# Late gate rows, weighing of v and the last tail of a three-stage kernel, rearranged

## The edit

GpSimd weighs v of a tile before it fades the state. The stabiliser scan of chunks 2 to 5, one instruction of 512 columns in unit 3, becomes four scans of 128 columns, in units 0, 0, 1 and 3. The load of the scanned rows moves from unit 4 to 5 of SyncE's list, the late differences (GpSimd) and the mask rows of the late chunks (ScalarE) from unit 5 to 6, the turning of the late gates (TensorE) and the copy of their columns (VectorE) from unit 9 to 8. In unit 3 the sum of squares follows the tanh of the next unit. The last 64 result rows are multiplied, added and stored in two halves of 256 columns.

```diff
--- before.py
+++ after.py
@@ -67,7 +67,8 @@
 LATE = GATES * (CH - C2)
 GROUPS = B * 2
 EARLY = 8
-G2 = (3, 5, 6, 6, 7)
+SCAN_AT = (0, 0, 1, 3)
+G2 = (4, 6, 6, 6, 7)
 WARM = (12, 0, 2, 1, 0, 14, 4, 4, 0, 0)
 
 
@@ -216,7 +217,8 @@
         st_ps = bank[7]
         xt_ps = lambda t, m: (bank[1], bank[0], bank[5])[m][:, 0:P] if t == 1 else bank[7 if t else 4][:, P * m:P * m + P]
         cols_ps = lambda p: bank[7][:, H * DV + (2 * GATES if p == 1 else 0):]
-        last_ps = bank[5]
+        last_ps = bank[5:7]
+        half_of = lambda k: slice(TB // 2 * k, TB // 2 * k + TB // 2)
         fill_ps = lambda early: bank[7] if early else bank[2]
 
 
...
@@ -330,10 +332,22 @@
 
             def store(n):
 
-                for m, (src, s, count) in enumerate(((y_out[0][:], out0_ready, n + 1), (y_out[1][:], *((out1_ready, n + 1) if n < B1 - B0 - 1 else (out1_last, 1))),
-                                                     (y_tail[0:R], tail_done, B0 + n + 1))):
-                    sp.wait_ge(s, count)
-                    sp.dma_start(outT[P * m:P * m + src.shape[0], bass.ts(n, TB)], src).then_inc(y_stored, 16)
+                last = n == B1 - B0 - 1
+                for m in range(2):
+                    if m == 0:
+                        sp.wait_ge(out0_ready, n + 1)
+                    elif last:
+                        sp.wait_ge(out1_last, 1)
+                    else:
+                        sp.wait_ge(out1_ready, n + 1)
+                    sp.dma_start(outT[P * m:P * m + P, bass.ts(n, TB)], y_out[m][:]).then_inc(y_stored, 16)
+                if not last:
+                    sp.wait_ge(tail_done, B0 + n + 1)
+                    sp.dma_start(outT[2 * P:DM, bass.ts(n, TB)], y_tail[0:R]).then_inc(y_stored, 16)
+                    return
+                for k in range(2):
+                    sp.wait_ge(tail_done, B0 + n + 1 + k)
+                    sp.dma_start(outT[2 * P:DM, bass.ts(2 * n + k, TB // 2)], y_tail[0:R, half_of(k)]).then_inc(y_stored, 16)
 
             sp.dma_start(fi_row[:, :, 0], fi_first).then_inc(gates_in, 16)
             load_qk(0)
@@ -391,7 +405,7 @@
                     load_gate(TURN_AT[u] + 2)
             for n in range(B1 - B0):
                 store(n)
-            sp.wait_ge(y_stored, 16 * 3 * (B1 - B0))
+            sp.wait_ge(y_stored, 16 * (3 * (B1 - B0) + 1))
 
 
         @block.gpsimd
@@ -494,8 +508,8 @@
                         pool.wait_ge(cols_done, 2)
                     if t == 2 * B:
                         pool.wait_ge(cols_done, 3)
+                    weigh_v(t)
                     fade_state(t)
-                    weigh_v(t)
 
 
         @block.scalar
@@ -686,7 +700,7 @@
 
             def squares_later(u):
 
-                return u + 1 in SCORE_AT and u + 1 not in ENDS
+                return u == 3 or u + 1 in SCORE_AT and u + 1 not in ENDS
 
             mask_rows(0, 1)
             mask_columns(0)
@@ -786,6 +800,16 @@
                                              flat(m_row)[:, a - 1:a] if p else LOWEST,
                                              ALU.add, ALU.max).then_inc(m_done, 1)
 
+            def late_stabiliser(c):
+
+                part = lambda x: x[:, c]
+                if c == C2:
+                    dve.wait_ge(m_done, 2)
+                else:
+                    dve.wait_ge(m_part, c - C2)
+                nc.vector.tensor_tensor_scan(part(m_row), part(f_row), part(i_row), m_row[:, c - 1, L - 1:L],
+                                             ALU.add, ALU.max).then_inc(m_done if c == CH - 1 else m_part, 1)
+
             def first_logs():
 
                 dve.wait_ge(m_done, 1)
@@ -1074,8 +1098,10 @@
                 dve.wait_ge(y_stored, 16 * 3 * (B1 - B0 - 1))
                 nc.vector.tensor_tensor(y_tail[0:R], y_ps[2][0:R], swap[0:R], ALU.add).then_inc(tail_part, 1)
                 dve.wait_ge(tail_part, 1)
-                dve.wait_ge(out_done, UNITS)
-                nc.vector.tensor_tensor(y_tail[0:R], last_ps[0:R], y_tail[0:R], ALU.add).then_inc(tail_done, 1)
+                for k in range(2):
+                    dve.wait_ge(out_done, UNITS + k)
+                    nc.vector.tensor_tensor(y_tail[0:R, half_of(k)], last_ps[k][0:R, 0:TB // 2], y_tail[0:R, half_of(k)],
+                                            ALU.add).then_inc(tail_done, 1)
 
             def early_scale(t):
 
@@ -1154,15 +1180,16 @@
                     rest_wo(n)
                 if u in OUT_AT and u < SPLIT:
                     normalise(OUT_AT[u])
-                if u == G2[0]:
-                    stabiliser(2)
+                for c in range(C2, CH):
+                    if u == SCAN_AT[c - C2]:
+                        late_stabiliser(c)
                 if u == G2[2]:
                     late_sums()
                 if u == G2[3]:
                     late_rests()
                 if u == G2[4]:
                     late_decays()
-                if u == 9:
+                if u == 8:
                     take_columns(2)
                 if u in ENDS:
                     e = ENDS.index(u)
@@ -1431,9 +1458,10 @@
                         pe.wait_ge(lo_done, u + 1)
                     pe.matmul(y_ps[m][:], w_hi, lo, start=False, stop=True).then_inc(bank_done[m], 1)
 
-                for i, (part, x) in enumerate(((w[:, 2 * P:DM + R], hi), (w[:, DM:DM + P], hi), (w[:, 2 * P:DM + R], lo))):
-                    mm = pe.matmul(last_ps[:], part, x, start=i == 0, stop=i == 2)
-                mm.then_inc(out_done, 1)
+                for k in range(2):
+                    for i, (part, x) in enumerate(((w[:, 2 * P:DM + R], hi), (w[:, DM:DM + P], hi), (w[:, 2 * P:DM + R], lo))):
+                        mm = pe.matmul(last_ps[k][:, 0:TB // 2], part, x[:, half_of(k)], start=i == 0, stop=i == 2)
+                    mm.then_inc(out_done, 1)
 
             pe.wait_ge(setup_pool, 1)
             keep_clock_up(WARM[0], True)
```

More of the change, by code:

```diff
@@ L259, in build @@
             sem(n) for n in ("gv_rounded", "gv_ready", "wo_rounded", "wo_ready"))
-        yhi_done, swap_done, tail_done, y_moved, out0_ready, out1_ready, out1_last, tail_part = (
-            sem(n) for n in ("yhi_done", "swap_done", "tail_done", "y_moved", "out0_ready", "out1_ready", "out1_last", "tail_part"))
+        yhi_done, swap_done, tail_done, y_moved, out0_ready, out1_ready, out1_last, tail_part, m_part = (
+            sem(n) for n in ("yhi_done", "swap_done", "tail_done", "y_moved", "out0_ready", "out1_ready", "out1_last", "tail_part", "m_part"))
         block = ctx.enter_context(nc.Block())
```

## What the kernel has to compute

```python
q, k, v: (2, 8, 768, 40); i_gate, f_gate: (2, 8, 768); o_gate: (2, 8, 768, 40)
for t in range(S):
    m_new = np.maximum(f_gate[:, :, t] + m, i_gate[:, :, t])
    f_stab = np.exp(f_gate[:, :, t] + m - m_new)
    i_stab = np.exp(i_gate[:, :, t] - m_new)
    m = m_new
    C = f_stab[:, :, None, None] * C + i_stab[:, :, None, None] * np.einsum('bhd,bhe->bhde', vt, kt)
    n = f_stab[:, :, None] * n + i_stab[:, :, None] * kt
    h_tilde = np.einsum('bhde,bhe->bhd', C, qt)
    nq = np.einsum('bhd,bhd->bh', n, qt)[:, :, None]
    y[:, :, t] = 1.0 / (1.0 + np.exp(-o_gate[:, :, t])) * h_tilde / np.maximum(np.abs(nq), 1.0)
x = y as (1536 tokens, 320)
xn = x / np.sqrt(np.mean(x * x, axis=-1, keepdims=True) + 1e-06) * rms_g
g = xn @ w_gate;  x = (g * sigmoid(g) * (xn @ w_val)) @ w_out        # d_ff 1536
return (sigmoid(x @ w2_gate) * (x @ w2_val)) @ w2_out               # d_ff 1536
```

## Where the time went without the edit

| what | value |
|---|---|
| time, median of 3 runs (lowest to highest) | 470.62 us (470.47 to 474.57) |
| profiled execution: time, span | 470.63 us, 468.8 us |
| PE busy (matmuls) | 457.6 us, 98% |
| DVE busy | 225.5 us, 48% |
| ACT busy | 184.9 us, 39% |
| POOL busy | 27.0 us, 6% |
| granted TensorE clock, mean | 0.999 |

### Its profile

One profiled execution on the slowest core, in us unless ns is written; L12 is line 12 of the kernel. 1 busy time (PEld: TensorE's weight loads), 2 busy tenths in 40 slices (PEclk: granted clock), 3 DMA queues, 4 the chain that ended last, 5 costly groups with the idle time before them and its releaser, 6 DMA issues.

```text
span 468.8 us, 7881 instructions
## 1 busy us (share of the span) xinstructions
PE 457.6 (98%) x3064; PEld 377.5 (81%) x3064; DVE 225.5 (48%) x447; ACT 184.9 (39%) x379; POOL 27.0 (6%) x59
## 2 busy tenths in 40 slices
PE   7899899999999999999999999999999999999997
PEld 4588888878888887888888888888888888888885
DVE  5988657776566453645455552222322222322222
ACT  6755545543543432454454552222322222322222
POOL 4311101101010000000000000000000000000000
PEclk9999999999999999999999999999999999999999
DMA  7664035630201300002322200000000000100001
GB/s 211 193 208 127 24 98 174 197 91 15 72 22 38 124 2 0 2 0 95 97 96 95 83 0 0 2 0 1 25 31 1 0 1 0 57 1 0 1 0 57
DMA packets 15757, 26.30 MB, mean 56 GB/s; under 512 B 2248, under 2 KB 10664, under 8 KB 15720
## 3 DMA queue, kind: packets, MB, share of 16 engines
q1 hardware_dynamic: 15496, 25.68, 17.9%
q10 hardware_dynamic: 224, 0.12, 0.1%
HBM read 23.55 MB, written 1.97 MB: 54 GB/s over the span
## 4 chain that ended last, share of the span: by engine, by line
PE 85%; issue 6%; DVE 5%; ACT 1%; POOL 1%; DMA 1%; SPq 0%; DVEq 0%; POOLq 0%; ACTq 0%
PE bank L1346 50%; PE bank L1408 7%; PE bank L1409 6%; PE bank L1410 6%; PE bank L1416 3%; PE bank L1417 3%; PE pair L1286 2%; PE pair L1263 1%; PE bank L1353 1%; PE pair L1300 1%; PE pair L1252 1%; PE bank L1318 1%; DVE gv_split L1012 1%; PE bank L1333 1%; DMA fi_row<-fi_first 1%
## 5 line engine op out<-in xcount | busy, mean ns | idle before, releaser
L1346 PE MATMUL bank<-x_hi,gv_split 128*128 128x512 f32 (+1 forms) x780 | 236.8, 374 | 2.3 <-DVE hid L1028 1.8
L1346 PEld LDWEIGHTS bank<-x_hi,gv_split 128*128 128x128 f32 x780 | 143.1, 188 | 29.1 <-issue 3.3
L1346 PE MATMUL bank<-x_lo,gv_split 128*128 128x512 f32 (+1 forms) x436 | 161.4, 373 | 0.0
L1041 DVE TENSOR_TENSOR hid<-hid,bank 128x512 f32<-128x512 f32 x48 | 33.0, 687 | 132.4 <-PE bank L1346 132.4
L611 ACT ACTIVATE hid_hi<-hid 128x512 fp32r<-128x512 f32 (+1 forms) x78 | 46.6, 598 | 121.4 <-DVE hid L1041 90.5
L1346 PEld LDWEIGHTS bank<-x_lo,gv_split 128*128 128x128 f32 x436 | 82.0, 188 | 14.2
L604 ACT ACTIVATE hid<-bank 128x512 f32<-128x512 f32 (+1 forms) x78 | 43.9, 562 | 118.0 <-PE bank L1346 87.3
L1048 DVE TENSOR_TENSOR hid_lo<-hid,hid_hi 128x512 fp32r<-128x512 f32 (+1 forms) x78 | 51.3, 658 | 42.7 <-ACT hid_hi L611 42.7
L1408 PE MATMUL bank<-hid_hi,wo_split 128*128 128x512 f32 (+1 forms) x154 | 59.7, 388 | 0.0
L1410 PE MATMUL bank<-hid_hi,wo_split 128*128 128x512 f32 (+1 forms) x154 | 57.5, 373 | 0.0
L1409 PE MATMUL bank<-hid_lo,wo_split 128*128 128x512 f32 (+1 forms) x154 | 57.5, 373 | 0.0
(11 more groups left out here) (164 smaller groups left out, 354.9 us busy)
## 6 DMA issues: line engine op xcount, KB each, us to landing
gv_raw<-wgv SPq DMA_DIRECT2D x24, 384.0 KB, 3.1
qk_tile<-qk SPq DMA_DIRECT2D x24, 160.0 KB
wo_raw<-wo SPq DMA_DIRECT2D x24, 160.0 KB, 3.2
v_sb<-v SPq DMA_DIRECT2D x12, 168.0 KB, 4.3
gate<-og SPq DMA_DIRECT2D x12, 160.0 KB, 3.7
k_sb<-k SPq DMA_DIRECT2D x10, 160.0 KB, 4.5
outT<-y_out SPq DMA_DIRECT2D x6, 256.0 KB, 2.0
outT<-y_tail SPq DMA_DIRECT2D x3, 128.0 KB, 2.3
```

The costliest lines, as they stand in the source:

```text
L1041: ins = nc.vector.tensor_tensor(h, h, v_ps[:, 0:size], ALU.mult)
L1346: mm = pe.matmul(ps[:, 0:size], lhs, rhs, start=(i == 0), stop=whole and i == len(passes) - 1)
```

## Timing with the edit

Change in run time: -0.46%.

The changed kernel takes 469.40 us (median of 21 runs, 469.30 to 470.65), the kernel before 470.73 us (21 runs, 470.44 to 474.57). The ratio is 0.9954, 95% interval 0.9939 to 0.9969: 1.5 to 2.9 us less. The ratio shows a larger gain than the medians do, because 8 of the 21 runs of the kernel before took 472.1 us or more and none of the changed kernel did; the means are 471.67 and 469.48 us. Faster, by less than 1%.

The account below looks back on a forecast made before the run. TensorE was taken to bound the kernel, busy 457.6 of 468.8 us, so only its waits could be won: 1.0 + 0.1 = 1.1 us, from 470.62 to 469.5 us, range 468.6 to 470.5.

Parts of the forecast that it names:

- The wait near 70 us is removed and not given back: 1.0 us: TensorE near 70 us: taking columns one unit earlier and weighing first removes 1.0 us; no later wait of that size follows.
- The sum, 1.1 us, is what the change is worth: Whole kernel: 1.0 us near 70 us plus 0.1 us net earlier, from 470.62 to 469.5 us, 0.2%.
- Everything in the first 50 us together gains 0.1 us: Units 0 to 5: gated values perhaps 0.4 us earlier, last normalisation 0.4 us later; net 0.1 us, between -0.4 and +0.7.
- Weighing v before fading the state gains little near 31 us: TensorE near 31 us: most of the 0.7 us wait goes, but TensorE only arrives earlier at the stall near 47 us.
- The stall of 1.58 us stands behind the scan of 1.27 us, and four chunks in place of one scan win and lose about the same: Near 47 us: one chunk, about 0.4 us, stays; three, about 1.2 us, enter units 0 and 1, half or more absorbed.
- The halved tail is worth nothing: At the end: the 0.68 us add becomes two halves, each stored by its own issue of about 0.47 us; net about 0.

## Review

### Why the prediction was right in the median and too small in the mean

The main cause of the gain is one wait. In the kernel before, TensorE paused about 1.0 us near 70 us for the weighted v of tile 4. VectorE copied that tile's gate columns only at the end of unit 9, behind weights whose DMA was late. With the columns taken in unit 8 and nothing else changed, the kernel takes 469.53 us and no execution of 11 had a lowered clock; with everything changed it takes 469.4 us. The removal of this pause does two things: it saves its length, and with it goes the lowered clock that 43 of 76 executions of the kernel before had.

Step by step:

- *The wait near 70 us is removed and not given back: 1.0 us.* Right. Moving the columns back to unit 9 in the changed kernel costs 0.9 us.
- *The sum, 1.1 us, is what the change is worth.* This step failed: its term of 1.0 us priced a pause of TensorE at its own length and put the clock at nothing. The gain is 1.5 to 2.9 us by the interval. In the kernel before, the pause is often followed by a stretch at half the clock: in one profiled execution of a kernel with the same order there (columns in unit 9, state faded first), 1.05 us of waiting and then a granted clock of 0.50 for three us, which cost 1.7 us more. In 43 of 76 executions of the kernel before the mean clock was 0.993 or 0.996 and the time mostly 2 us and more above the others; in 27 of the changed kernel this happened once. So the means differ by 2.2 us (471.67 to 469.48). Half of it is waiting: the 13 runs of before that took less than 472 us have a median of 470.52 us, 1.1 us above the changed kernel. The other half is clock. The profile that the prediction was made from was of an execution whose clock stayed up, but one of the three times of before, 474.57 us against 470.47 and 470.62, looks like such a case (its clock is not on record), and the prediction does not account for it. A mean clock of 0.996 instead of 1.0 over 470 us is 1.9 us: digits that look harmless hide more than the pause's own length.
- *Everything in the first 50 us together gains 0.1 us.* The sign was wrong: TensorE starts the unit near 57 us at 57.76 us in the changed kernel and at 57.62 us in the kernel before, 0.14 us later. That the median came out at 469.4 us all the same, against 469.5 us forecast, is in part luck: the tail, put at nothing, gained about what this term lost.
- *Weighing v before fading the state gains little near 31 us.* Right for the waiting: alone it gave 0.4 us at full clock, and the wait near 31 us came back as one of 0.65 us near 42 us. It was not seen that this order can also bear on the clock. In the changed kernel with the columns back in unit 9, 1 of 12 executions had a lower clock with v weighed first, and 8 of 12 with the state faded first. Which pause did it is not shown: fading first lengthened the one near 70 us from 0.67 to 1.06 us and the one near 31 us from 0.87 to 1.55 us, and in the one profile of it the clock fell near 31 us. Nor is the order enough by itself: as the only edit it left 6 of 12 executions at a lower clock.
- *The stall of 1.58 us stands behind the scan of 1.27 us, and four chunks in place of one scan win and lose about the same.* The path was wrong in part. In the kernel before the scan was only the last of two conditions: ScalarE's tanh, behind the squares of tile 3, ended at 47.09 us, and VectorE took its result at 47.34 us. The scan cut in four without the moved squares left 1.41 us of the stall. The effect had the wrong direction too: with one scan in unit 3 the changed kernel takes 469.14 us, so the split costs 0.3 us. Two terms were short. Four scans of 128 columns take 0.97 + 0.47 + 0.47 = 1.91 us, one of 512 takes 1.27 us, so VectorE got 0.6 us more work. And VectorE's idle pieces took up less than half of the chunks: tile 3's gating moved from 45.74 to 46.72 us, 1 us late, where 0.4 us was assumed. From it hang the squares, root, transposes and `x_lo` that release unit 6; that the gain would be taken back along this chain was foreseen.
- *The halved tail is worth nothing.* Nearly: with the tail whole the kernel took 0.1 to 0.2 us more. The second issue does follow the first (1.11 us for both) and ends 0.19 us later than the single one did, yet the span ends 0.1 us earlier; that the smaller last transfer pays for it is the likely reason, not a shown one.

What stays open. Pauses of about equal length are followed by the lower clock in one execution and not in another: 1.05 us near 70 us was, 1.04 and 1.06 us there were not; 1.55 us near 31 us was in one kernel and was not in another, and 1.58 us near 47 us never was in the profiles. Where the second lowering of the executions at 0.993 falls in the kernel before is open too; only one lowering was seen in any one profile, near 31 us or near 71 us. The counts point in part to 31 us: the two kernels whose profiles have a pause of 1.55 us there had 5 of 12 executions each at 0.993, the kernel before with 0.67 us there 12 of 76, and the kernel where v is weighed first and that wait is gone none of 12; yet the kernel with only the columns taken earlier kept its 0.67 us there and had no lowered clock in 11. And one execution of the changed kernel with the tail whole took 474.35 us at a mean clock of 0.985, which none of this explains.

### What to carry to other kernels

In this kernel a pause of the matmul engine cost its length and, in a share of the executions, a stretch at half the clock. So look at the spread of the times and at the third digit of the mean clock before adding up waits, and take away first the pause whose length varies with a DMA. On an engine that works in order, put what a distant consumer needs (here weight splits and a scan) behind what the critical chain needs (here a tile's normalisation): with the scan in one piece, moving it and two normalisations took this kernel from 469.14 to 467.33 us. Before you credit a wait to the instruction that ended last, look how far behind it the next condition stood; here it was 0.25 us of 1.58. Cutting one instruction into pieces to fit gaps pays only if the gaps are there at those places and the pieces' fixed cost fits in them too.

### What the runs showed of the hardware that was not expected

- In four profiled executions a pause of TensorE of 1.05 to 1.90 us in an otherwise full stream was followed by a granted clock of 0.50 for some 3.4 us (1.7 us lost, at half the clock). Other profiled pauses, of 1.04 to 1.58 us, were not, and a kernel in which the pause of 1.58 us near 47 us was the only one over 0.7 us after the start had no lowered execution in 11.
- A scan of 32 x 128 took 0.47 us and one of 32 x 512 took 1.27 us on VectorE, so four short ones cost half as much again.
- Three DMA issues of the same kind from SyncE took 2.53 us in one execution and 3.41 us in another; where they took 0.88 us longer, the pause near 70 us was 1.54 us instead of about the 0.6 us expected. Over the profiled executions of all kernels with the columns in unit 9 that pause lay between 0.67 and 1.90 us. In the one of 1.90 us TensorE had also arrived 0.46 us earlier than in the kernel before.
